# A layered mixture kernel on one core: one table of powers, another order in the routed stage, the last dense block by row tile, and matmuls of constants

## The chip, the core and the metric

The kernel runs on one core of a Trainium2 chip. A core has five engines that run their own instruction streams and wait for each other by semaphores: TensorE (PE: matmuls from SBUF into PSUM, with its weight loads PEld), VectorE (DVE), ScalarE (ACT), GpSimd (POOL) and SyncE (SP, which here only issues DMAs). The metric is the time of one execution on the device in microseconds; the median of three runs before the change is 1286.45.

## What is computed

Three layers, one behind the other, over 4 sequences of 768 tokens with 8 heads of 48 columns (3072 rows of 384):

```python
def _attn_ref(r, k, v, w, u):
    ...
    for t in range(S):
        kt, vt, rt = (k[:, :, t], v[:, :, t], r[:, :, t])
        cur = np.einsum('bhd,bhe->bhde', u[None] * kt, vt)
        y[:, :, t] = np.einsum('bhd,bhde->bhe', rt, state + cur)
        state = w[None, :, :, None] * state + np.einsum('bhd,bhe->bhde', kt, vt)

def _moe_ref(x, domain_probs, w1, w2):        # 4 experts of 1024, each over all rows
    p = domain_probs / (domain_probs.sum(-1, keepdims=True) + 1e-09)
    for e in range(E):
        h = np.maximum(x @ w1[e], 0.0)
        out += p[:, e:e + 1] * (h @ w2[e])

def _moe2_ref(x, w_gate, w1, w2):             # 8 experts of 1024, 384 rows each
    logits = x @ w_gate
    order = np.argsort(-logits.flatten())     # pairs of token and expert, largest first
    for idx in order:
        tok, e = (int(idx) // E, int(idx) % E)
        if assigned[tok] >= 0 or counts[e] >= cap:
            continue
        assigned[tok] = e
        counts[e] += 1
    for e in range(E):
        mask = assigned == e
        out[mask] = np.maximum(x[mask] @ w1[e], 0.0) @ w2[e]
```

## The kernel before

Every matrix product of the two mixtures is made of three (`three`, L1043 to L1047): each operand is split into a high part (`xs_hi`, `w_hi`, `h_hi`, made on ScalarE or GpSimd) and what that leaves (`xs_lo`, `w_lo`, `h_lo`, made on VectorE or GpSimd).

*Attention.* 24 chunks of 128 tokens, six to a sequence. With `w` to the power of the place in the chunk, the recurrence becomes products of matrices: VectorE scales the keys, `ks = rk * pow_k` (L598), and the receptances, `rs = rk * pow_r` (L603); TensorE multiplies them (`scores`, L997), VectorE copies the lower triangle over diagonals that ScalarE has laid out (`masked_scores`, L619), TensorE adds up the outputs (L1022, L1024, and with the state `st` L1029) and each chunk's share of the state (`summed`, L1006). VectorE adds that to the state (L652, `st_sum`), GpSimd decays it (L464, `st`), ScalarE and VectorE take the output apart into `xs_hi` and `xs_lo` (L342, L627). GpSimd also makes `ruk` (L431, L433, summed by VectorE in L609) and `kp` (L439). `pow_k` lies in SBUF, `pow_r` in PSUM; both come at the start from `w` by 6 squarings, scans and a reciprocal (L564 to L575). SyncE loads a chunk's `rk` and `rkv` three chunks ahead (`refill`) and slips in the first expert's eight weight tiles at chunks 6 to 13.

*Dense mixture.* 4 experts by 6 blocks of 512 rows: for each of 8 tiles of 128 hidden columns a first product (`up`), the split of the result, and a second product (`down`) for each of four row tiles; then VectorE adds the block to `x_tok` (L693). Tables for the routed stage are made on VectorE between attention and dense stage (L662 to L679). Behind the last block: its sum, 12 transposes (L1090), two kinds of copies (L371, L732), 24 small matmuls for the logits of its rows (L1096); those of the other rows VectorE makes under the products (L721).

*Routed mixture.* Expert by expert, the one that has its full number of takers with the highest threshold comes first. VectorE and TensorE find that threshold in six rounds: VectorE compares the keys with candidates (`find`, L810), TensorE counts (`counts`, L1107), VectorE judges (L817), TensorE narrows (`narrowed`, L1121). `close` names the expert (`eids`, L831, for which SyncE loads its weights) and keeps what is `left` (L833); `again` (L837 and `prefer`) updates the keys, `settle` with TensorE's `ties` decides equal keys, `remove` takes out the rows, `place` with TensorE's `ranks` gives each row its place, `spots` (L788) makes a one-hot matrix from which TensorE's `numbers` (L1145) gets the row numbers (`number`, L797). GpSimd then gathers these rows (L503) by the numbers, TensorE transposes them (L1155), and the products follow (`products`, in parts of three matmuls, so that the counts for the next expert lie between them, in an order written out by hand). GpSimd makes the low parts of the weight tiles (`weights`, L497), four ahead. At the end ScalarE copies the three row tiles out (L404) and GpSimd scatters them (L492).

## Time and profile before

| | us |
|---|---|
| three runs | 1286.11, 1286.45, 1291.55 |
| the profiled execution | 1285.54 (span of its instructions 1283.5, mean granted clock 0.964) |
| busy in the span: TensorE / VectorE / GpSimd / ScalarE | 1195.7 / 562.9 / 387.4 / 307.0 |
| moved by DMA | 81.25 MB, mean 63 GB/s |

In the rows further down, a timeline row is: start, duration, engine, line of the kernel, operation, what it writes and reads, and in brackets the time that its engine was idle before it and who ended that. Rows of several equal instructions are merged (x24). The granted clock is a share of TensorE's full speed: 1.00 is 2.4 GHz, 0.50 is 1.2 GHz. Stages on this time axis: attention 14 to 125, dense mixture 125 to 928, logits and first routing 928 to 978, routed products 978 to 1272, last scatter.

### The profile page before, as it was taken

Reading aid. Unit: us, or ns where it says so; the run is one execution under the profiler, and the core shown is the slowest. Engines: PE = TensorE matmul, PEld = TensorE weight load, DVE = VectorE, ACT = ScalarE, POOL = GpSimd, SP = SyncE. Lnnn points to the kernel's source line nnn. Section 1 sums busy time; section 2 is a strip of 40 time slices with the busy share of each in tenths; the row PEclk is TensorE's granted clock in tenths of the full one; section 3 lists DMA queues with packets and bytes.
Section 4 is the critical chain, followed back from the end, with each engine's and each line's share of the span. In section 5 each row is a group of like instructions: output and inputs, shape, how many; then the busy total and the mean of one; then the engine's idle time right before and its main releaser. Section 6 shows DMA issues by size and latency. Waiting matters only on the chain.

```text
span 1283.5 us, 22575 instructions
## 1 busy us (share of the span) xinstructions
PE 1195.7 (93%) x8490; PEld 1081.2 (84%) x8490; DVE 562.9 (44%) x1374; ACT 307.0 (24%) x665; POOL 387.4 (30%) x309
## 2 busy tenths in 40 slices
PE   4888999999999999999999999999947789999996
PEld 4777899999999999999999999999836678888996
DVE  8998222222222222222222237666664466666511
ACT  4776111111111111111111111111102133333451
POOL 5999200004300002500001700000004345565883
PEclk9999999999999999999999999999955789999998
DMA  6883200001100000200000100000012333343530
GB/s 249 309 300 112 82 0 0 0 1 49 50 0 0 0 0 25 74 0 0 0 0 0 37 37 25 25 24 10 15 60 83 117 105 99 116 135 92 168 104 31
DMA packets 28021, 81.25 MB, mean 63 GB/s; under 512 B 3664, under 2 KB 7120, under 8 KB 27856
## 3 DMA queue, kind: packets, MB, share of 16 engines
q1 hardware_dynamic: 24912, 71.32, 16.9%
q0 software_dynamic: 3072, 9.44, 2.2%
q8 instruction: 23, 0.38, 0.1%
q14 instruction: 14, 0.11, 0.0%
HBM read 71.31 MB, written 9.44 MB: 63 GB/s over the span
## 4 chain that ended last, share of the span: by engine, by line
PE 83%; DVE 9%; issue 5%; POOL 2%; DMA 0%; ACT 0%; DVEq 0%; SPq 0%; ACTq 0%; POOLq 0%
PE ps L1045 26%; PE ps L1047 25%; PE ps L1046 25%; PE ps L1107 2%; DVE att L619 1%; DVE rs L603 1%; DVE ks L598 1%; DVE xs L627 1%; POOL w_lo L497 1%; PE ps L1121 1%; PE ps L1155 1%; PE ps L997 0%; DVE at_least L810 0%; POOL xg L503 0%; DVE st_sum L652 0%
## 5 line engine op out<-in xcount | busy, mean ns | idle before, releaser
L684 DVE SCALAR_TENSOR_TENSOR h_lo<-ps,h_hi 128x512 fp32r<-128x512 f32 x192 | 132.6, 691 | 473.9 <-ACT h_hi L368 473.7
L1045 PE MATMUL ps<-w_hi,h_hi 128*128 128x384 f32 x960 | 329.1, 343 | 1.2 <-DVE h_lo L684 1.2
L1047 PE MATMUL ps<-w_hi,h_lo 128*128 128x384 f32 x960 | 324.0, 337 | 0.0
L1046 PE MATMUL ps<-w_lo,h_hi 128*128 128x384 f32 x960 | 323.2, 337 | 0.0
L1045 PE MATMUL ps<-xs,w_hi 128*128 (+1 forms) x768 | 298.1, 388 | 9.3 <-POOL w_lo L497 6.4
L1047 PE MATMUL ps<-xs,w_lo 128*128 (+1 forms) x768 | 295.4, 385 | 0.0
L1046 PE MATMUL ps<-xs,w_hi 128*128 (+1 forms) x768 | 295.1, 384 | 0.0
L368 ACT ACTIVATE h_hi<-ps 128x512 fp32r<-128x512 f32 x192 | 115.2, 600 | 680.3 <-PE ps L1047 680.3
L497 POOL TENSOR_TENSOR w_lo<-w_raw,w_hi 128x768 fp32r<-128x768 f32 x64 | 116.0, 1835 | 284.2 <-ACT w_hi L377 283.8
L423 POOL TENSOR_TENSOR w_hi<-w_raw,zero_t 128x768 fp32r<-128x768 f32 x26 | 38.2, 1468 | 515.4 <-PE ps L1047 515.4
L1045 PEld LDWEIGHTS ps<-w_hi,h_hi 128*128 128x128 f32 x960 | 181.0, 189 | 8.5 <-issue 1.6
L1046 PEld LDWEIGHTS ps<-w_lo,h_hi 128*128 128x128 f32 x960 | 181.2, 189 | 6.1
L1047 PEld LDWEIGHTS ps<-w_hi,h_lo 128*128 128x128 f32 x960 | 180.9, 188 | 0.0
L1045 PEld LDWEIGHTS ps<-xs,w_hi 128*128 128x128 f32 x768 | 147.0, 191 | 30.0 <-POOL w_lo L497 6.5
L1047 PEld LDWEIGHTS ps<-xs,w_lo 128*128 128x128 f32 x768 | 147.3, 192 | 22.9
L1046 PEld LDWEIGHTS ps<-xs,w_hi 128*128 128x128 f32 x768 | 147.5, 192 | 19.4
L721 DVE SCALAR_TENSOR_TENSOR terms<-x_tok,wg_b 128x384 f32<-128x384 f32 x160 | 79.4, 551 | 0.0
L392 ACT ACTIVATE h_hi<-ps 128x384 fp32r<-128x384 f32 x64 | 31.5, 492 | 164.0 <-PE ps L1047 164.0
L324 ACT ACTIVATE att<-cf,own 128x128 f32<-128x128 f32 x192 | 58.7, 388 | 29.1 <-DVE own L609 29.1
L377 ACT ACTIVATE w_hi<-w_raw 128x768 fp32r<-128x768 f32 x64 | 53.7, 839 | 30.4 <-DMA w_raw<-experts 30.2
L754 DVE SCALAR_TENSOR_TENSOR h_lo<-ps,h_hi 128x384 fp32r<-128x384 f32 x64 | 35.3, 553 | 58.0 <-ACT h_hi L392 57.3
L693 DVE SCALAR_TENSOR_TENSOR x_tok<-ps,p_n,x_tok 128x384 f32 x68 | 37.3, 610 | 42.3 <-PE ps L1047 42.3
(159 smaller groups left out, 1003.4 us busy)
## 6 DMA issues: line engine op xcount, KB each, us to landing
w_raw<-experts SPq DMA_DIRECT2D x96, 384.0 KB, 3.4
rkv<-rkv_tok SPq DMA_DIRECT2D x24, 576.0 KB, 5.5
rk<-rk_t SPq DMA_DIRECT2D x24, 512.0 KB, 4.4
x_rows<-x_tok SPq DMA_DIRECT2D x6, 768.0 KB, 3.5
wg_b<-w_gate_rows SPq DMA_DIRECT2D x1, 1536.0 KB, 6.3
xg<-x_rows,idx POOLq DMA_INDIRECT x24, 3.2
out<-yo,idx POOLq DMA_INDIRECT x24, 2.6
u_b<-u_rows SPq DMA_DIRECT2D x1, 192.0 KB, 2.8
```

The lines of the kernel that those rows point to most:

```text
L324: d = eng.activation(att[:, b, h % 2, h // 2, :], ident, ACT.Copy, scale=own[:, b, h:h + 1])
L368: eng.activation(h_hi[:, f % SLOTS, :], ps[:, 4 + f % SLOTS, :], ACT.Relu).then_inc(b_hi, 1)
L377: eng.activation(w_hi[:, f, :], w_raw[:, f, :], ACT.Copy).then_inc(m_wh, 1)
L423: eng.tensor_tensor(w_hi[:, f, :], w_raw[:, f, :], zero_t[:].to_broadcast([P, 2 * DM]), ALU.add).then_inc(w_h, 1)
L497: eng.tensor_tensor(w_lo[:, f, :], w_raw[:, f, :], w_hi[:, f, :].bitcast(fp32), ALU.subtract).then_inc(w_ok, 1)
L684: eng.scalar_tensor_tensor(out=h_lo[:, f % SLOTS, :], in0=ps[:, 4 + f % SLOTS, :], scalar=0.0, in1=h_hi[:, f % SLOTS, :].bitcast(fp32), op ...
L693: eng.scalar_tensor_tensor(out=here, in0=ps[:, t, 0:DM], scalar=p_flat[:, bass.ds(n * TPB + t, 1)], in1=here, op0=ALU.mult, op1=ALU.add).t ...
L721: last = eng.scalar_tensor_tensor(out=terms[:, half, i, :], in0=x_tok[:, bass.ds(tb * TPB + (t - TPB), 1), :].rearrange("p a d -> p (a d)" ...
L754: eng.scalar_tensor_tensor(out=h_lo[:, f % SLOTS, 0:CAP], in0=ps[:, 4 + f % SLOTS, 0:CAP], scalar=0.0, in1=h_hi[:, f % SLOTS, 0:CAP].bitca ...
L1045: eng.matmul(out, a_hi, b_hi_, start=first, stop=False)
L1046: eng.matmul(out, a_hi, b_lo_, start=False, stop=False)
L1047: return eng.matmul(out, a_lo, b_hi_, start=False, stop=last)
```

## The change

1. *One table of powers.* VectorE scans `w` up to the 64th power only, copies it into the upper half of one PSUM table and its reciprocals, backwards, into the lower half. `rs` reads this table forwards and `ks` backwards; only a copy for the transposed powers stays in SBUF. The reference point of a chunk is thus its middle.
2. *State.* At a sequence's first chunk `st_sum` is a copy, and its last chunk makes no `kp`, no sum and no `st` (`NS` is 5).
3. *Loads.* `refill` leaves out the padding rows of `rk` (two transfers of 48 partitions); `rkv` goes ahead of `rk` at the start; the first expert's weights come at every second chunk from 6 to 20.
4. *Into the dense stage.* The first product needs only the chunk before the last; shares of the domains (`shares`) are made before the last `xs_lo`, the tables (`tables`) behind the first block's `h_lo`. ScalarE waits for one second product less from the third tile on.
5. *Last dense block.* `ending`: the last two tiles' second products go row tile by row tile, with its sum, transposes, copy and logits behind each.
6. *Routed order.* For the first expert `settle`, `place` and `spots` come ahead of `again` and `remove`, and the numbers go inside `again`; the first gather comes ahead of the weights, the rows after two of them, and all eight weight tiles of the first expert come ahead of the second gather. `left` lies in PSUM and `own_t` of the last expert reads PSUM; `low_part` 6 goes into `close`. The last scatter goes row tile by row tile.
7. *Matmuls of constants.* `keep_busy(n)`: n matmuls of 512 bf16 columns into an unused bank, at five places of the first routing, 53 in all.

```diff
-            for f in range(FT):
-                refill(1 + f // NC, f % NC)
-                eng.dma_start(w_raw[:, f, :], experts[f]).then_inc(w_in[f], 16)
...
-                load(rk, rk_t, g + SLOTS, c % SLOTS, a_rk)
+                for lo, _ in HEADS:
+                    eng.dma_start(rk[lo:lo + D, c % SLOTS, :, :], rk_t[g + SLOTS, lo:lo + D, :, :]).then_inc(a_rk[c % SLOTS], 16)
...
+            for g in range(NC, TILES - SLOTS):
+                refill(g // NC, g % NC)
+                if (g - NC) % 2 == 0:
+                    f = (g - NC) // 2
+                    eng.dma_start(w_raw[:, f, :], experts[f]).then_inc(w_in[f], 16)
...
-                    eng.wait_ge(b_l2, k0 + (f + 2))
+                    eng.wait_ge(b_l2, k0 + (f + (2 if f < 2 else 1)))
...
-                weights(s, LOOK)
-                weights(s, LOOK + 1)
+                ahead = FT if s == 0 else LOOK + 2
+                for f in range(LOOK, ahead):
+                    weights(s, f)
                 if s + 1 < E2:
                     gather(s + 1, [(p_tk, 2 * s + 1)])
...
-            for f in range(LOOK):
-                weights(0, f)
             gather(0, [])
+            weights(0, 0)
+            weights(0, 1)
             for c in range(KC):
                 rows(0, c)
+            for f in range(2, LOOK):
+                weights(0, f)
...
-            scatter(E2 - 1, 2 * E2 - 1)
+            then_dma((p_tk, 2 * E2 - 1))
+            for b in range(QB):
+                eng.wait_ge(m_y, (E2 - 1) * QB + QB + (b + 1))
+                put(E2 - 1, b)
...
-            step(eng.reciprocal(sq[:, 1, :], sq[:, 0, :]))
-            for _ in range(6):
-                step(eng.tensor_tensor(sq[:, 1, :], sq[:, 1, :], sq[:, 1, :], ALU.mult))
-            step(eng.tensor_copy(pow_r[:, :, 0:1], sq[:, 1, :].unsqueeze(2)))
             for a in range(PAIRS):
-                scan = eng.tensor_tensor_scan(pow_r[:, a, 1:CH], sq[:, 0, a:a + 1].to_broadcast([P, CH - 1]), zeros_f[:, 0:CH - 1],
-                                              sq[:, 1, a:a + 1], ALU.mult, ALU.add)
+                scan = eng.tensor_tensor_scan(steps_w[:, a, 1:CH // 2 + 1], sq[:, 0, a:a + 1].to_broadcast([P, CH // 2]), zeros_f[:, 0:CH // 2],
+                                              1.0, ALU.mult, ALU.add)
             step(scan)
-            step(eng.tensor_tensor(pow_k[:], pow_r, sq[:, 0, :].unsqueeze(2).to_broadcast([P, PAIRS, CH]), ALU.mult))
-            step(eng.tensor_copy(sq[:, 3, :], pow_k[:, :, CH - 1]))
-            eng.reciprocal(pow_k[:], pow_k[:]).then_inc(a_pk, 1)
+            eng.tensor_copy(powers[:, :, CH // 2:CH], steps_w[:, :, 0:CH // 2])
+            step(eng.reciprocal(powers[:, :, 0:CH // 2][:, :, ::-1], steps_w[:, :, 1:CH // 2 + 1]))
+            eng.tensor_copy(pow_ks[:], pow_k).then_inc(a_pk, 1)
...
-                eng.tensor_tensor(flat(ks[:, par]), rk[:, slot, 1, :], flat(pow_k[:]), ALU.mult).then_inc(a_ks, 1)
+                eng.tensor_tensor(ks[:, par], by_pair(rk[:, slot, 1, :]), pow_k, ALU.mult).then_inc(a_ks, 1)
...
+                    if c < NS:
+                        added = ps[:, 6, 0:DM].rearrange("p (a e) -> p a e", a=PAIRS)
...
+                        if c == 0:
+                            eng.tensor_copy(st_sum[:], added).then_inc(a_sm, 1)
+                        else:
+                            eng.tensor_tensor(st_sum[:], st[:], added, ALU.add).then_inc(a_sm, 1)
...
+                    if last and c == NC - 2:
+                        shares()
...
             close(0)
-            again()
             settle(0)
-            remove()
             place(0)
             spots(0, TILES)
+            again(lambda: number(0))
+            remove()
             find(1, 0)
             judge(1, 0)
-            number(0)
...
-                step(eng.scalar_tensor_tensor(out=left[:], in0=om[:], scalar=-float(E2), in1=left[:], op0=ALU.add, op1=ALU.add))
+                step(eng.scalar_tensor_tensor(out=left, in0=om[:], scalar=-float(E2), in1=left, op0=ALU.add, op1=ALU.add))
...
+                    if f == 1:
+                        eng.wait_ge(a_lo, TILES + 2)
...
+                rows(0)
+                rows(1)
+                turn(0)
+                rows(2)
+                turn(1)
+                rows(3)
+                logits(0)
+                turn(2)
+                logits(1)
+                turn(3)
+                logits(2)
+                logits(3)
...
-            eng.wait_ge(a_lo, TILES + 2)
+            eng.wait_ge(a_lo, TILES + 1)
...
+            def keep_busy(n):
+
+                for _ in range(n):
+                    eng.matmul(ps[:, 5, :], upper_b, cb[:, 0:512], start=True, stop=True)
...
+            keep_busy(16)
             for t in range(STEPS):
                 counts(0, t)
                 narrowed(0, t)
+            keep_busy(5)
             ties(0)
+            keep_busy(3)
             ranks(0)
+            keep_busy(18)
             numbers(0)
-            for t in range(3):
+            keep_busy(11)
+            for t in range(2):
                 counts(1, t)
                 narrowed(1, t)
             for c in range(KC):
                 gathered(0, c)
+            counts(1, 2)
+            narrowed(1, 2)
...
-            products(E2 - 1, 0, 2 * FT * KC)
+            products(E2 - 1, 0, KC * (2 * FT - 2))
+            for b in range(QB):
+                down_part(E2 - 1, FT - 2, b)
+                down_part(E2 - 1, FT - 1, b)
```

The three places where the order moves most, engine by engine, as the built programs have it (lines are those of each version).

VectorE, first expert, behind `left`; before (`keys` to `pref` are `again`, the next three `settle`, then `remove`):

```order
L833 SCALAR_TENSOR_TENSOR left<-om,left 128x1
L837 TENSOR_TENSOR keys<-keys,ps 128x192
L759 TENSOR_REDUCE ps<-keys 128x24
L760 TENSOR_TENSOR val<-keys,ps 128x192
L761 TENSOR_TENSOR val<-val,ps 128x192
L762 TENSOR_REDUCE ps<-val 128x24
L763 TENSOR_TENSOR pref<-val,ps 128x192
L839 TENSOR_TENSOR ps<-ps,taken 128x24
L844 SCALAR_TENSOR_TENSOR ps<-ps,flags 128x24
L845 TENSOR_TENSOR own_t<-ps,flags 128x24
L846 SCALAR_TENSOR_TENSOR cum<-ps,own_t 128x24
L850 SCALAR_TENSOR_TENSOR taken<-own_t,ps 128x24
```

and after (`own_t` and `cum` end `settle`, `pos` to `rhs` are `place`, `onehot` is `spots`, then `again` begins; the numbers, `idx`, stand third in it):

```order
L886 TENSOR_TENSOR own_t<-ps,flags 128x24
L887 SCALAR_TENSOR_TENSOR cum<-ps,own_t 128x24
L816 SCALAR_TENSOR_TENSOR pos<-ps,own_t 128x24
L817 TENSOR_SCALAR ps<-pos 128x24
L818 TENSOR_SCALAR ps<-pos 128x24
L819 SCALAR_TENSOR_TENSOR blk<-pos,ps 128x24
L820 SCALAR_TENSOR_TENSOR ps<-blk,ps 128x24
L822 SCALAR_TENSOR_TENSOR rhs<-blk,ps 128x24x2 x3
L827 TENSOR_TENSOR onehot<-ps,cb 128x3072
L878 TENSOR_TENSOR keys<-keys,ps 128x192
L796 TENSOR_REDUCE ps<-keys 128x24
L836 TENSOR_REDUCE idx<-ps 128x3
```

Six instructions of `again` and those of `remove` moved from before the one-hot matrix to behind it, and the numbers from behind the next find into `again`.

GpSimd at the start of the routed stage (`xg` is the gather, `w_lo` the low part of a weight tile, `xs` the low part of the rows); before:

```order
L497 TENSOR_TENSOR w_lo<-w_raw,w_hi 128x768 x4
L486 TENSOR_TENSOR tick<-zero_t 128x1
L503 DMA xg<-x_rows,idx 128x384 x3
L508 TENSOR_TENSOR xs<-xf,xs 128x384 x3
L497 TENSOR_TENSOR w_lo<-w_raw,w_hi 128x768 x2
L486 TENSOR_TENSOR tick<-zero_t 128x1
L503 DMA xg<-x_rows,idx 128x384 x3
L497 TENSOR_TENSOR w_lo<-w_raw,w_hi 128x768 x6
```

and after:

```order
L495 TENSOR_TENSOR tick<-zero_t 128x1
L515 DMA xg<-x_rows,idx 128x384 x3
L509 TENSOR_TENSOR w_lo<-w_raw,w_hi 128x768 x2
L520 TENSOR_TENSOR xs<-xf,xs 128x384 x3
L509 TENSOR_TENSOR w_lo<-w_raw,w_hi 128x768 x6
L495 TENSOR_TENSOR tick<-zero_t 128x1
L515 DMA xg<-x_rows,idx 128x384 x3
L509 TENSOR_TENSOR w_lo<-w_raw,w_hi 128x768 x4
L520 TENSOR_TENSOR xs<-xf,xs 128x384 x3
```

The first gather moved ahead of the weight tiles, and the second one from behind the sixth of the first expert's eight to behind the eighth.

TensorE from the end of the first expert's last round to the second expert's first count (`cb` are the matmuls of constants); before:

```order
L1126 MATMUL ps<-okays,units 128x8
L1132 MATMUL ps<-flags,cb 128x24
L1133 MATMUL ps<-cum,cb 128x24
L1134 MATMUL ps<-above,cb 128x24
L1139 MATMUL ps<-own_t,cb 128x24
L1140 MATMUL ps<-cum,cb 128x24
L1145 MATMUL ps<-rhs,onehot 128x6 x24
L1107 MATMUL ps<-pref,at_least 63x8 x24
```

and after:

```order
L1206 MATMUL ps<-okays,units 128x8
L1179 MATMUL ps<-cb 128x512 x5
L1212 MATMUL ps<-flags,cb 128x24
L1213 MATMUL ps<-cum,cb 128x24
L1214 MATMUL ps<-above,cb 128x24
L1179 MATMUL ps<-cb 128x512 x3
L1219 MATMUL ps<-own_t,cb 128x24
L1220 MATMUL ps<-cum,cb 128x24
L1179 MATMUL ps<-cb 128x512 x18
L1225 MATMUL ps<-rhs,onehot 128x6 x24
L1179 MATMUL ps<-cb 128x512 x11
L1187 MATMUL ps<-pref,at_least 63x8 x24
```

Between the same instructions stand 5, 3, 18 and 11 matmuls of constants.

## Rows read from the trace of the kernel before

**Rows 1.** The page: chain by engine (part 4); granted clock (part 2).

```profile
PE 83%; DVE 9%; issue 5%; POOL 2%; DMA 0%; ACT 0%; DVEq 0%; SPq 0%; ACTq 0%; POOLq 0%
...
PEclk9999999999999999999999999999955789999998
```

**Rows 2.** Timeline, VectorE: start us, us, engine, line, operation, out<-in.

```profile
4.58 0.18 DVE L564 RECIPROCAL sq<-sq 128x4 f32<-128x4 f32 x1 [0.80 <-DVE left L558]
...
6.18 2.81 DVE L569 TENSOR_TENSOR_SCAN ps<-sq,zeros_f 128x127 f32<-128x127 f32 x4
...
9.95 3.35 DVE L575 RECIPROCAL pow_k<-pow_k 128x512 f32<-128x512 f32 x1
```

**Rows 3.** Two lines (ns min/median/max); busy us in 27 us (columns: rows 7).

```profile
L598 DVE TENSOR_TENSOR ks<-rk,pow_k x21: 783/1261/1354, 26.4 to 114.0; 128x512 f32<-128x512 f32 x21
...
L603 DVE TENSOR_TENSOR rs<-rk,ps x20: 673/673/676, 27.7 to 110.7; 128x512 f32<-128x512 f32 x20
...
58.00:85.00 27.00, 23.19 (x488) 20.38 (x480) 27.00 (x51) 19.99 (x70) 26.53 (x25) 1.00 0.94 336
```

**Rows 4.** Timeline: the `rs` of chunk 4 and that of chunk 23.

```profile
31.63 0.68 DVE L603 TENSOR_TENSOR rs<-rk,ps 128x512 f32<-128x512 f32 x1
...
115.17 0.68 DVE L603 TENSOR_TENSOR rs<-rk,ps 128x512 f32<-128x512 f32 x1
```

**Rows 5.** Timeline, TensorE: the first product of the dense stage, its first second-layer product.

```profile
125.44 0.49 PE L1045 MATMUL ps<-xs,w_hi 128*128 x1 [1.62 <-DVE xs L627]
...
133.00 0.44 PE L1045 MATMUL ps<-w_hi,h_hi 128*128 128x384 f32 x1 [1.17 <-DVE h_lo L684]
```

**Rows 6.** Timeline behind the last dense block: transposes, logits, their copy.

```profile
930.16 1.53 PE L1090 MATMUL ps<-cf,x_tok 128*128 128x128 f32 x12 [2.44 <-DVE x_tok L693]
...
932.38 2.85 PE L1096 MATMUL ps<-wg,x_t 128*128 128x8 f32 x24 [0.69 <-ACT x_t L371]
...
935.34 0.19 DVE L735 COPY keys<-ps 128x32 f32<-128x32 f32 x1 [3.35 <-PE ps L1096]
```

**Rows 7.** Stretches: us; busy PE, PEld, DVE, ACT, POOL; clock, DMA share, GB/s.

```profile
920.00:925.00 5.00, 5.00 (x29) 4.74 (x28) 3.38 (x11) 0.61 (x2) 0.00 (x0) 1.00 0.00 0
...
935.00:940.00 5.00, 0.69 (x12) 0.60 (x12) 4.32 (x13) 0.00 (x0) 0.00 (x0) 0.55 0.01 2
...
985.00:990.00 5.00, 5.00 (x49) 4.00 (x49) 1.65 (x5) 1.22 (x2) 2.42 (x2) 0.50 0.00 0
```

**Rows 8.** Timeline: first expert's `again`, one-hot matrix, numbers; first routed product.

```profile
956.47 0.35 DVE L837 TENSOR_TENSOR keys<-keys,ps 128x192 f32<-128x192 f32 x1
...
962.14 3.35 DVE L788 TENSOR_TENSOR onehot<-ps,cb 128x3072 bf16<-128x3072 f32 x1
...
968.18 0.15 DVE L797 TENSOR_REDUCE idx<-ps 128x3 int32<-128x6 f32 x1
...
977.89 0.66 PE L1045 MATMUL ps<-xs,w_hi 128*128 128x384 f32 x1 [0.85 <-POOL xs L508]
```

**Rows 9.** Timeline, TensorE: behind the seventh weight tile; counts for the third expert.

```profile
1014.64 0.69 PE L1045 MATMUL ps<-xs,w_hi 128*128 128x384 f32 x1 [6.41 <-POOL w_lo L497]
...
1028.69 0.94 PE L1107 MATMUL ps<-pref,at_least 128*63 128x8 bf16 x24
...
1034.94 0.76 PE L1107 MATMUL ps<-pref,at_least 128*32 128x8 bf16 x24
```

**Rows 10.** `left`; waits on `h_lo` 1050-1190 (us, times, longest); a rank's wait.

```profile
1073.08 1.19 DVE L833 SCALAR_TENSOR_TENSOR left<-om,left 128x1 f32<-128x1 f32 x1
...
PE ps L1155 <- DVE h_lo L754: 3.6, 3, 1.2
...
1201.82 0.19 PE L1139 MATMUL ps<-own_t,cb 128*128 128x24 bf16 x1 [0.74 <-DVE cum L962]
```

**Rows 11.** Timeline: the last product, the last scatter.

```profile
1271.52 0.34 PE L1047 MATMUL ps<-w_hi,h_lo 128*128 128x384 f32 x1
...
1276.54 0.97 POOL L492 DMA_INDIRECT out<-yo,idx  x1 [0.30 <-issue]
```

More of the change, by code:

```diff
@@ L115, in layered_mixture_kernel @@
         ones_f = new("ones_f", [P, TILES])
-        left = new("left", [P, 1])
         pos = new("pos", [P, TILES])
@@ L725, in logits @@
                     last.then_inc(l_dv, 1)
-                low_parts(tb + before, logits)
-                add(tb + before, tb)
-            for c in range(1, KC, 2):
-                eng.wait_ge(l_ps, c + 1)
-                eng.tensor_copy(x2_t[:, c, :], ps[:, c, :]).then_inc(l_ev[1], 1)
+                low_parts(tb + before, logits, final)
+                add(tb + before, tb, final)
+                if final:
+                    logits(FT - 1)
+            with eng.Fori(1, NTB - 1) as tb:
+                last_expert(tb)
+            last_expert(NTB - 1, True)
             eng.wait_ge(l_dv, 2 + FT * (NTB - 1))
@@ L1060, in up, with down_rows @@
                     m.then_inc(b_l1, 1)
+                def down_rows(f, t):
+                    here = slice(t * P, (t + 1) * P)
+                    return three(ps[:, t, 0:DM], h_hi[:, f % SLOTS, here], h_lo[:, f % SLOTS, here],
+                                 w_hi[:, f, DM:2 * DM], w_lo[:, f, DM:2 * DM], f == 0, f == FT - 1)
                 def down(f):
@@ L1066, in down @@
                     for t in range(TPB):
-                        here = slice(t * P, (t + 1) * P)
-                        m = three(ps[:, t, 0:DM], h_hi[:, f % SLOTS, here], h_lo[:, f % SLOTS, here],
-                                  w_hi[:, f, DM:2 * DM], w_lo[:, f, DM:2 * DM], f == 0, f == FT - 1)
+                        m = down_rows(f, t)
                     m.then_inc(b_l2, 1)
```

243 lines of the change are left out of this document (143 added, 100 removed).

## The prediction, made before the change was run

> **What bounds the kernel now.** I read the page's shares first: the chain that ended last is 83% TensorE, 9% VectorE and 5% "issue" [rows 1]. Most of the span is matmul time that this change leaves alone; what can move lies where TensorE waits or runs at its lower clock. The clock line shows the second: full everywhere except four slices from about 930 to 1060 us and the last ones [rows 1]. Then the timelines, stage by stage.
>
> In the attention stage (14 to 125 us) VectorE never rests: 27.00 busy in 27 us, beside GpSimd 26.53, TensorE 23.19 and ScalarE 19.99 [rows 3]. A chunk takes (115.17 - 31.63) / 19 = 4.40 us [rows 4]. In it one instruction stands out: the product `ks`, with both inputs in SBUF, takes 1.26 us in the middle case, while `rs`, of the same shape with one input in PSUM, always takes 0.67 [rows 3]. GpSimd works beside both; only `ks` is held up. The dense stage (133 to 927) is TensorE without a gap. The routed stage begins serially, and there the rest is found.
>
> **The parts, with their prices**, against the profiled execution's own 1285.5 us (span 1283.5); the median of the three runs, 1286.45, is 0.9 above it.
>
> *Tables of powers.* The old ones run on VectorE from 4.58 to 13.30, and the first `ks` follows [rows 2]. New: four scans of 64 columns instead of 127 (2.81 falls to 1.4), a copy of 256 elements (half of `rs`: 0.3), a reciprocal of 256 (3.35 falls to 1.7), a copy of 512 (0.7), hand-overs 0.3: 4.4 instead of 8.7. Gain **4.3**, bounds 3 and 4.6. What is late next is GpSimd's product of chunk 0, which waits only for the first load and leaves some 1 us.
>
> *The chunk loop.* `ks` now reads the powers from PSUM, so I price it as `rs`: 1.26 - 0.67 = 0.59 less. The sum at a sequence's last chunk goes (three quarters of `rs`, 0.5, once in six chunks: 0.09). VectorE alone would then need 4.40 - 0.68 = 3.72. The others, scaled from 27 us to a chunk: TensorE 23.19 / 27 x 4.40 = 3.8; GpSimd 4.3, less what `ks` held it up (as much again, 0.5) and less two of its 24 products a sequence (0.3): 3.5. So three engines end within 0.3 us of each other, and each will wait for the others at some point. I take 3.83, midway between 3.72 and a chunk that loses 0.2 in hand-overs: 0.57 x 19 = **10.8**. Bounds: 13, and 5.7 if the chunk stays at 4.1. The four chunks ahead of these start while TensorE is slow to follow: **1** (0 to 2.4, that is 4 x 0.59). `ks` reads its powers backwards, and no row here shows an operand read so; that is the first rival.
>
> The Trainium skill (SBUF — State Buffer, Who interferes with whom) says that a VectorE instruction with at most one SBUF input does not contend with GpSimd at all; the steady 0.67 of `rs` [rows 3] agrees. By that rule alone the chunk would be VectorE's 3.72, 2 us more gain than I take.
>
> The loads: from 58 to 85 us the transfers ran at 336 GB/s with their engines 0.94 busy [rows 3]. The change drops the padding of `rk` (512 KB to 384 KB a chunk) and spreads the first weights over 15 chunks instead of 8: per chunk 0.98 and some 0.2 MB, at 3.83 us 307 GB/s. That fits if two transfers of 48 rows go at the pace of one of 128. The Trainium skill (DMA: Bandwidth & Descriptors, Rules for kernel authors) speaks against it: use 128 partitions, and do not split by partition halves, since the parts queue behind each other. What that would do here is the second rival.
>
> *Into the dense stage.* The first product waits 1.62 us for the last `xs` [rows 5]; after, it needs only the chunk before and starts at 123.8. The first second-layer product starts at 133.00, waiting 1.17 for an `h_lo` that stood behind the tables [rows 5]; the tables now go between later `h_lo`, where VectorE has little to do. Then TensorE's own three tiles end last: 27 products of 0.23 (512 columns, at the pace of [rows 7]) from 123.8, 130.1. Gain **2.7** (1.5 to 3, since ScalarE's first `h_hi` stands behind the weights' copies).
>
> *Last dense block.* From the end of its products (930.16 - 2.44 = 927.72) to the copy of the logits at 935.34 it takes 7.6 us, one thing after another: sums, twelve transposes in 1.53, copies, logits in 2.85 [rows 6]. By row tile, the first sums and transposes go under the products. Behind the last product remain 0.7 for the last sum, 0.4 transposes each for tiles 2 and 3, 0.7 logits for each of four tiles, partly in the waits: some 3.7; and 0.6 of earlier transposes now stand between the products. Gain 7.6 - 4.3 = **3.3** (2 to 4).
>
> *First expert's rows.* VectorE's order changes: `again` (from 956.47) and `remove` go behind `spots` (962.14), and the numbers come inside `again` instead of behind the next find (968.18) [rows 8]. That is 3.5 us earlier to the one-hot matrix, less 0.8 that the constants cost; numbers near 964. GpSimd now gathers first and splits two weight tiles before the rows instead of four. The rows land near 971, TensorE takes them after the second count, and the first routed product moves from 977.89 [rows 8] to about 974.7. Gain **3.2** (1 to 4.5). The find for the second expert starts 1.4 us later; TensorE's order, which had its fourth count wait behind two products, hides it.
>
> *Matmuls of constants.* 53 of 512 columns. At full clock 29 matmuls of 384 columns start in 5 us, one in 0.17 [rows 7], so a constant one costs 0.23, at half 0.46. The first 16 fill 3.7 us of a wait of 4.2, the preparation of the keys; without that cover, at half clock, the first count is 3 late. The next 8 will find the clock at half: it fell at 935 to 940, after 2.44 us of idleness and 2.85 us of 8-column logits [rows 6, 7], and the count rounds are of that kind. They delay ties and ranks by the 0.8 above. The 18 and the 11 fit their gaps, the making of the one-hot matrix and `again`, if the clock rises in them. But behind the 11 come 8 us of counts before the first product, so I expect half clock there again: gain **0**, bounds -3 and +6.
>
> *The wait of the seventh weight tile.* GpSimd's last two low parts stand behind the second gather; TensorE waits 6.41 us until 1014.64 [rows 9] and is then at half clock. From 1008.23, where it stopped, to the count at 1028.69 is 20.5 us; two rounds at full clock behind that take 1034.94 - 1028.69 = 6.25 [rows 9]. After, all weights come first and the clock stays: three rounds at 3.1, the transposes 1.6, less 0.9 of the first count already done: 10.1. Gain **10.4**, bounds 5 and 11. Late next is the gather itself, whose rows land just as TensorE arrives.
>
> *Later rounds.* `left` with both inputs in SBUF takes 1.19 us; a neighbour of that size in the chain takes under 0.2. Behind it TensorE waits three times, 1.2 each [rows 10]. With `left` in PSUM: **3.1**. Its like, `own_t`, makes TensorE wait 0.74 [rows 10]: **0.7**. *End.* TensorE ends at 1271.86 and the last of three scatters starts at 1276.54, 4.7 later [rows 11]. By row tile two copies and one scatter run under the products, and the last starts 1.2 behind: **3.5** (2.5 to 4).
>
> Sum: 4.3 + 10.8 + 1 + 2.7 + 3.3 + 3.2 + 0 + 10.4 + 3.1 + 0.7 + 3.5 = 43.0. 1285.5 - 43.0 = 1242.5; with half of the distance to the median, **1243**.
>
> **Rivals.**
> - *Backward reading is slow (slower than before).* Place: `ks` in each chunk. For: no row shows such an operand, and a 512-element instruction can take 3.35 us, as the reciprocal does [rows 2]. Against: `rs`, its like, takes 0.67. The gains outside the loop are 31 us, so over 24 chunks it decides once `ks` costs 1.26 + 31 / 24 = 2.6 us. At 3.35, 2.1 more a chunk: 1285.5 - 31 + 50 = 1304.
> - *The loads bind, or the loop falls short.* If each 48-row transfer takes what a whole one takes, a chunk moves the time of 1.6 MB, at 357 GB/s (336 / 0.94) 4.6 us: the loop gains nothing, 1255. Midway, or with three engines in each other's way, 1249 to 1253. For: 0.94 busy [rows 3]. Against: rows of the same size, fewer bytes.
> - *The freed wait turns into another.* The gather lands when TensorE comes; if that or a fresh fall of the clock keeps 5 of the 10.4: 1248.
> - *The clock holds into the first products* (the constants do what they are for). Then the second expert's first rounds, at half clock before, run at the later rounds' pace: 5 to 6 us, 1237. The Trainium skill (TensorE: Matmul & The Clock Gate, Part 1) has sustained matmuls release the clock, which is this case. Against: from 985 to 990 the engine is busy 5.00 of 5 us and the clock still half, counts lying between its products [rows 7]. That the constants change nothing is my forecast.
>
> **How the numbers follow.** Forecast 0.52; loads or loop short 0.20; another wait 0.12; clock holds 0.13; backward reading 0.03. The forecast's own bounds give about 1237 to 1249. Reaching to the clock's case below and into the loop's case above, I give 1232 to 1254; outside stay the worst of the loop's case and backward reading. Faster by over 0.5% (below 1280, about what a measurement here can tell from no change) is all but the last case: 0.96; same 0.01; slower 0.03.
>
> **What would show it.** `ks` at 0.67 in all chunks, and two `rs` 3.8 to 3.9 apart; first `ks` near 9.4; no gap on TensorE ahead of the seventh weight tile; the first routed product some 10 us behind the numbers; the waits for `h_lo` in the later rounds gone; the last scatter under 2 us behind the last product. The forecast is wrong if `rs` stay over 4.1 apart, if the second expert's count rounds still take 4.5 us behind a new gap, or if the constants delay ties or numbers by more than 2 us.

## The result, and where the time went

The changed kernel takes 1256.4 us (median; 1287.4 for the kernel before beside it): ratio 0.9746, 95% interval 0.9712 to 0.978. One of the four executions behind this median took 6527 us, where the other three took 1253.6 to 1257.4; the ratio leaves it out. Measured again later, in five rounds on another occasion, it was 1253.5 against 1286.3: 0.977, interval 0.973 to 0.981. So it is about 2.4% faster, some 31 to 33 us; the prediction said 43, 1243 us, with 1254 as its upper end.

The profiled execution of the changed kernel took 1255.3 us (span 1253.1), 30.3 less than the 1285.5 of before. Part 4 of its page, the chain by engine, and the clock line of part 2:

```profile
PE 84%; DVE 6%; POOL 4%; DMA 3%; issue 2%; SPq 0%; DVEq 0%; ACT 0%; POOLq 0%; ACTq 0%
...
PEclk9999999999999999999999999999996889999999
```

Against [rows 1], VectorE (6% for 9) and "issue" (2 for 5) have less of the chain; GpSimd has 4% where it had 2, and transfers 3% where they had none. That is the first sign. The same landmarks in both traces, as differences between neighbouring ones, give each term of the sum. The last column is for an experiment told below, `x_whole_again`, the changed kernel with one of its edits taken back:

| stretch | predicted gain | changed kernel | x_whole_again |
|---|---|---|---|
| start to the first `rs` (tables) | 4.3 | 5.1 | 5.1 |
| to the `rs` of chunk 4 | 1 | -0.3 | -0.2 |
| to the `rs` of chunk 23 (19 chunks) | 10.8 | **-2.5** | 9.1 |
| to the first second-layer product | 2.7 | 2.2 | 2.2 |
| to the copy of the logits | 3.3 | 3.6 | 3.6 |
| to the first routed product | 3.2 | 2.3 | 2.1 |
| to the third expert's first count | 0 | 1.5 | -0.3 |
| to its fourth count | 10.4 | 10.0 | 10.0 |
| to the last product | 3.8 | 5.1 | 5.3 |
| to the last scatter | 3.5 | 3.3 | 3.3 |
| sum | 43.0 | 30.3 | 40.2 |

One line is far off, the chunk loop, by 13.3 us; of the others none is off by more than 1.5, and together they are 0.6 off, since their errors cancel. Here is the loop in the changed kernel: `ks` between chunk 4 and the end (ns minimum, median, maximum), the two `rs` of [rows 4], and the stretch of [rows 3] (busy PE, PEld, DVE, ACT, POOL, clock, DMA share, GB/s):

```profile
L610 DVE TENSOR_TENSOR ks<-rk,ps x20: 666/678/690, 26.2 to 112.2; 128x512 f32<-128x512 f32 x20
...
26.82 0.67 DVE L615 TENSOR_TENSOR rs<-rk,ps 128x512 f32<-128x512 f32 x1
...
112.84 0.68 DVE L615 TENSOR_TENSOR rs<-rk,ps 128x512 f32<-128x512 f32 x1
...
58.00:85.00 27.00, 21.46 (x445) 18.12 (x445) 22.49 (x47) 18.57 (x65) 21.01 (x22) 1.00 1.01 258
```

`ks` is at 0.68 in every chunk, as wanted, and the chunk still takes (112.84 - 26.82) / 19 = 4.53 us, more than the 4.40 of before. VectorE is no longer full (22.49 of 27), nor is anyone else but the DMA engines: 1.01 busy, and moving 258 GB/s where they moved 336 at 0.94. Who waits is read from the waits of the stretch 30 to 125 us (total, times, longest):

```profile
POOL ruk L440 <- DMA rkv<-rkv_tok: 16.2, 14, 3.3
...
DVE own L621 <- POOL ruk L442: 11.6, 9, 1.7
```

GpSimd waits for `rkv` 14 times; before it was 0.7 us in two times. VectorE waits for the `ruk` that GpSimd makes of it. Yet it was not `rkv` that the change had touched: its transfers stand in the same queue as those of `rk`. The issues from 30 to 110 us (KB each, median us to landing), first of the kernel before, then of the changed one:

```profile
rkv<-rkv_tok SPq DMA_DIRECT2D x17, 576.0 KB, 6.1
rk<-rk_t SPq DMA_DIRECT2D x17, 512.0 KB, 4.5
```

```profile
rkv<-rkv_tok SPq DMA_DIRECT2D x16, 576.0 KB, 8.6
rk<-rk_t SPq DMA_DIRECT2D x32, 192.0 KB, 5.3
```

A transfer of 192 KB now lands later than one of 512 KB did, and the whole transfers of `rkv`, which the change left alone in the loop, land later too.

The packets in the trace say where the time goes (one packet moves one row; mean times from 30 to 110 us). Before, a row of `rk` (4 KB) and a row of `rkv` (4.5 KB) take 199 ns each; in the changed kernel they take 267 and 277. So the 96 rows of `rk` keep the DMA engines as long as its 128 rows did (96 x 267 ns is 25.6 us of one engine's time, 128 x 199 ns is 25.5), and the 128 rows of `rkv` cost 35.5 in place of 25.5. Leaving out rows of `rk` saved nothing there, and most of what was lost was lost on `rkv`.

Early in the loop, while the loads still have a lead (the first weight tile is issued at 36.53), the spacing shows what the loop would do without this: the `rs` of chunks 4 to 7 stand at 26.82, 30.66, 34.52 and 38.36, 3.85 apart, with VectorE full (13.00 of 13):

```profile
25.00:38.00 13.00, 13.00 (x283) 11.64 (x284) 13.00 (x28) 11.04 (x38) 12.13 (x13) 1.00 0.91 252
```

The next 12 us, with weight tiles in the queue, have VectorE at 8.88 of 12 and the DMA engines at 1.01. (The expectation of the first experiment says that the data of these chunks lay in SBUF before; they came in part transfers, but ahead of their use.)

### The profile page after: what moved, and what is told of

It is laid out like the page before. It is cut to its first block, busy times and chain, and to the rows that moved or that the text cites. A ratio compares the mean times of both kernels' runs of the same rounds, so it can differ in the third digit from the quotient of the medians.

```text
span 1253.1 us, 22630 instructions
## 1 busy us (share of the span) xinstructions
PE 1197.2 (96%) x8508; PEld 1074.4 (86%) x8511; DVE 538.0 (43%) x1361; ACT 306.7 (24%) x667; POOL 372.4 (30%) x302
## 4 chain that ended last, share of the span: by engine, by line
PE 84%; DVE 6%; POOL 4%; DMA 3%; issue 2%; SPq 0%; DVEq 0%; ACT 0%; POOLq 0%; ACTq 0%
PE ps L1085 26%; PE ps L1087 25%; PE ps L1086 25%; DMA rkv<-rkv_tok 3%; PE ps L1187 3%; POOL w_lo L509 1%; PE ps L1201 1%; PE ps L1179 1%; DVE at_least L849 1%; PE ps L1235 1%; DVE att L631 1%; POOL ruk L440 0%; POOL out L498 0%; DVE rs L615 0%; PE ps L1035 0%
## 5 line engine op out<-in xcount | busy, mean ns | idle before, releaser
L1085 PE MATMUL ps<-xs,w_hi 128*128 (+2 forms) x768 | 296.3, 386 | 0.9 <-POOL w_lo L434 0.5
L1087 PE MATMUL ps<-xs,w_lo 128*128 (+2 forms) x768 | 294.0, 383 | 0.0
L1086 PE MATMUL ps<-xs,w_hi 128*128 (+2 forms) x768 | 293.6, 382 | 0.0
L1085 PEld LDWEIGHTS ps<-xs,w_hi 128*128 128x128 f32 x768 | 145.9, 190 | 21.4 <-issue 1.9
L495 POOL TENSOR_TENSOR tick<-zero_t 128x1 f32<-128x1 f32 x16 | 3.1, 193 | 251.4 <-DVE idx L836 227.0
L725 DVE SCALAR_TENSOR_TENSOR x_tok<-ps,p_n,x_tok 128x384 f32 (+1 forms) x68 | 37.6, 612 | 78.6 <-PE ps L1087 78.6
```

What stands on the lines that cost most here:

```text
L725: eng.scalar_tensor_tensor(out=here, in0=ps[:, t, 0:DM], scalar=p_flat[:, bass.ds(n * TPB + t, 1)], in1=here, op0=ALU.mult, op1=ALU.add).t ...
L1085: eng.matmul(out, a_hi, b_hi_, start=first, stop=False)
L1086: eng.matmul(out, a_hi, b_lo_, start=False, stop=False)
L1087: return eng.matmul(out, a_lo, b_hi_, start=False, stop=last)
```

## The experiments

**What makes the loads slow.** Four kernels on one chip. The first takes the split of the refill back:

```diff
-                for lo, _ in HEADS:
-                    eng.dma_start(rk[lo:lo + D, c % SLOTS, :, :], rk_t[g + SLOTS, lo:lo + D, :, :]).then_inc(a_rk[c % SLOTS], 16)
+                load(rk, rk_t, g + SLOTS, c % SLOTS, a_rk)
...
-                eng.wait_ge(a_rk[slot], (n * (NC // SLOTS) + c // SLOTS) * 32 + 16)
+                eng.wait_ge(a_rk[slot], (n * (NC // SLOTS) + c // SLOTS) * 16 + 16)
```

> The changed kernel with one edit taken back: a refill of rk is again one transfer of all 128 rows (512 KB) in place of two of 48 rows (384 KB in all). Theory narrow: a transfer that covers few of the 128 rows of SBUF takes as long as a whole one, so the two cost more than the bytes they save. Then the loop runs at the 3.86 us a chunk that it shows between chunks 4 and 7 of the changed kernel, whose data lay in SBUF before: from 26.8 to about 100.2 instead of 112.8, 12.7 us less, 1243 to 1245. Theory bytes: the weight tiles spread over 15 chunks and the sheer bytes hold the loop; then 0.13 MB more a chunk at 258 GB/s is 0.5 us more, 5.0 a chunk and 1265. Theory order: it is the order of the waits on SyncE's queue; then the chunk stays at 4.53 and the time at 1256.

The second keeps two transfers, of 64 rows each; the third has one of 112 rows; the fourth is the kernel before with the split alone:

```diff
-                    eng.dma_start(rk[lo:lo + D, c % SLOTS, :, :], rk_t[g + SLOTS, lo:lo + D, :, :]).then_inc(a_rk[c % SLOTS], 16)
+                    eng.dma_start(rk[lo:lo + 64, c % SLOTS, :, :], rk_t[g + SLOTS, lo:lo + 64, :, :]).then_inc(a_rk[c % SLOTS], 16)
```

> The changed kernel, its two transfers of a refill of rk made 64 rows each (512 KB in all). Theory narrow, if what counts is that a transfer covers only a part of the rows: as slow as with 48 rows or slower, 4.5 to 5.0 us a chunk. Theory narrow, if what counts is the number 48: as fast as the whole one, 3.9 a chunk. Theory bytes: 5.0 a chunk, the same as one whole transfer.

```diff
-                for lo, _ in HEADS:
-                    eng.dma_start(rk[lo:lo + D, c % SLOTS, :, :], rk_t[g + SLOTS, lo:lo + D, :, :]).then_inc(a_rk[c % SLOTS], 16)
+                eng.dma_start(rk[0:64 + D, c % SLOTS, :, :], rk_t[g + SLOTS, 0:64 + D, :, :]).then_inc(a_rk[c % SLOTS], 16)
...
```

> The changed kernel with one transfer of rows 0 to 111 for a refill of rk (448 KB). Theory narrow: nearly the whole transfer's pace, 3.9 us a chunk, since 7 of 8 rows are covered. If a number of rows other than 128 is what is slow, 4.3 or more.

```diff
-                load(rk, rk_t, g + SLOTS, c % SLOTS, a_rk)
+                for lo in (0, 64):
+                    eng.dma_start(rk[lo:lo + D, c % SLOTS, :, :], rk_t[g + SLOTS, lo:lo + D, :, :]).then_inc(a_rk[c % SLOTS], 16)
...
```

The wait of `ks` for `rk`, not shown, counts one transfer in the third kernel and two in the fourth.

> The kernel before with nothing but the split: a refill of rk as two transfers of 48 rows. Theory narrow: the loads now bind the kernel before too, its chunk goes from 4.40 to 4.5 or more in the stretch with a weight tile in each chunk, and the time rises by 1 to 6 us. Theories bytes and order: fewer bytes, so the chunk stays at VectorE's 4.40 and the time at 1286.

A fifth, run later, cuts the 512 KB in two along the row, so that both parts still cover 128 rows:

```diff
-                for lo, _ in HEADS:
-                    eng.dma_start(rk[lo:lo + D, c % SLOTS, :, :], rk_t[g + SLOTS, lo:lo + D, :, :]).then_inc(a_rk[c % SLOTS], 16)
+                for i in range(2):
+                    eng.dma_start(rk[:, c % SLOTS, i, :], rk_t[g + SLOTS, :, i, :]).then_inc(a_rk[c % SLOTS], 16)
```

> The changed kernel with the same 512 KB for a refill of rk in two transfers as in x_two64, but cut the other way: each covers all 128 rows, one with the half for rs, one with the half for ks (2 KB a row). Theory rows (a transfer is slow when it does not cover all 128 rows): as the whole transfer, 3.9 to 4.0 us a chunk. Theory pieces (two transfers cost more than one, whatever they cover): near the 5.2 of x_two64, at least 4.3.

The stretch from 58 to 85 us again (columns as above), in the order `x_whole`, `x_two_columns`, `x_rows112`, `x_two64`, `x_before_split`, one fence each:

```profile
58.00:85.00 27.00, 25.25 (x548) 21.55 (x536) 26.72 (x56) 22.16 (x77) 24.55 (x25) 1.00 0.93 331
```

```profile
58.00:85.00 27.00, 25.17 (x548) 21.61 (x544) 26.24 (x55) 21.67 (x76) 24.64 (x26) 1.00 0.92 325
```

```profile
58.00:85.00 27.00, 24.43 (x444) 21.30 (x436) 22.03 (x46) 17.94 (x64) 21.41 (x22) 0.87 1.03 272
```

```profile
58.00:85.00 27.00, 20.36 (x380) 16.70 (x383) 20.05 (x43) 16.76 (x59) 18.23 (x19) 0.94 0.97 249
```

```profile
58.00:85.00 27.00, 21.96 (x444) 18.29 (x436) 26.50 (x46) 18.59 (x65) 21.40 (x23) 1.00 1.01 280
```

Read the last two numbers of each. With all 128 rows in each transfer, in one piece or two, 325 to 331 GB/s at 0.92 or 0.93; with fewer rows, 249 to 280 at 0.97 to 1.03. Of the versions of the changed kernel, only the first two have VectorE nearly full again. GpSimd's wait for `rkv` from 30 to 125 us, first in `x_whole`, then in `x_two64`, against 16.2 in the changed kernel:

```profile
POOL ruk L439 <- DMA rkv<-rkv_tok: 3.0, 5, 1.0
```

```profile
POOL ruk L440 <- DMA rkv<-rkv_tok: 28.8, 17, 3.5
```

The chunk, from the `rs` of chunk 4 to that of chunk 23, and the mean time of a row of `rkv`, whose transfers are the same in all of them:

| kernel | rk refill | us a chunk | a row of `rkv`, ns | time |
|---|---|---|---|---|
| `x_whole` | 1 x 128 rows, 512 KB | (101.28 - 26.35) / 19 = 3.94 | 193 | 1246.5 (3 rounds) |
| `x_two_columns` | 2 x 128 rows, 512 KB | (101.44 - 27.04) / 19 = 3.92 | 202 | 1241.9 (one) |
| `x_rows112` | 1 x 112 rows, 448 KB | (112.69 - 27.26) / 19 = 4.50 | 277 | 1261.3 (one) |
| changed kernel | 2 x 48 rows, 384 KB | 4.53 | 277 | 1256.4 |
| `x_two64` | 2 x 64 rows, 512 KB | (127.19 - 27.84) / 19 = 5.23 | 278 | 1267.6 (one) |
| `x_before_split` | 2 x 48 rows, 384 KB | (119.73 - 32.15) / 19 = 4.61 | 247 | 1284.3 (one) |

Theory bytes falls: the most bytes give the shortest chunk, and 512 KB give 3.92 or 5.23 by how they are cut. Theory order falls: the waits on the queue are the same in `x_two64` and `x_two_columns`. What counts, in the cases tried, is whether each transfer covers all 128 rows. But "half of the rows, half the pace" is too simple: 112 rows in one transfer are as slow as 48 in two, which was not what I expected of it (3.9). And it is not only the part transfer that is slow: beside it the rows of `rkv`, in whole transfers, take 247 to 278 ns in place of 193 to 202. What the part and the whole transfers get in each other's way at, no run shows.

The kernel before, with the split, turns slower in the loop too (4.40 to 4.61), but not by leaving VectorE idle (26.50 of 27 busy). From 58 to 85 us GpSimd waits 5.1 us for `rkv`, where it had waited for nothing, and `ks`, with both inputs in SBUF, takes 1.47 us in the mean where it took 1.25:

```profile
L599 DVE TENSOR_TENSOR ks<-rk,pow_k 128x512 f32<-128x512 f32 x6 | 8.8, 1466 | 0.0
```

How the one leads to the other is not shown. The kernel's single time shows nothing of the loss, where 1 to 6 us more were expected: 4.5 us lost by the first dense product (129.98 against 125.44) came back in the routed stage, where the clock returned 11.9 us behind the first product and not 19.0, of which the experiments on the constants tell more.

The changed kernel and `x_whole`'s were then run once more, five rounds beside each other:

> The changed kernel once more, unedited, beside the next one on the same chip: 1254 to 1258, chunks 4.5 apart. How far its runs lie apart tells how much the clock of the first routed expert, which rose 7 to 19 us behind its first product in the profiles so far, moves the time: theory clock, up to 6 us between runs whose loops are alike.

> The changed kernel with whole refills of rk, the same as x_whole, beside the unedited one on the same chip: 8 to 12 us less than that, 1244 to 1248.

1253.5 (runs from 1248.0 to 1264.0; 0.977, interval 0.973 to 0.981) and 1245.6 (1240.2 to 1250.5; 0.9695, interval 0.9665 to 0.9726). So whole refills are worth 8 to 10 us, and that version beats both kernels. In this profile of the unedited kernel, the fastest of its runs (1248.0), the chunk took (105.84 - 26.18) / 19 = 4.19 us, not the 4.5 that was expected, and the same stretch shows 282 GB/s:

```profile
58.00:85.00 27.00, 24.32 (x475) 21.07 (x478) 24.87 (x51) 20.35 (x71) 23.46 (x24) 0.94 1.02 282
```

The pace of the part transfers is thus not the same in all executions (258 there, 282 here, the DMA engines full in both; a row of `rkv` 277 ns and 255), and the loop's share of the gain is 11 us in one pair of profiles and 5 in the other. The four profiles of the loop with whole refills (`x_whole`, `x_whole_again` and the two kernels on constants below, which have the same loop) show 330 to 345 GB/s and 3.82 to 3.94 us a chunk.

**The powers in PSUM.** In the version with whole refills, `ks` reads a copy of the powers in SBUF:

```diff
             eng.tensor_copy(pow_ks[:], pow_k).then_inc(a_pk, 1)
+            eng.wait_ge(a_pk, 1)
...
-                eng.tensor_tensor(ks[:, par], by_pair(rk[:, slot, 1, :]), pow_k, ALU.mult).then_inc(a_ks, 1)
+                eng.tensor_tensor(ks[:, par], by_pair(rk[:, slot, 1, :]), pow_ks[:], ALU.mult).then_inc(a_ks, 1)
```

> The whole-transfer kernel (x_whole), but ks reads the powers from a copy in SBUF, forwards, as in the kernel before. Theory contention (the step in the prediction): ks goes back from 0.68 to 1.26 us beside GpSimd, a chunk from 3.94 to about 4.45, the loop ends 10 us later, about 1256. Rival, the gain came from the new tables, the last chunk's dropped work or the order of the loads: ks long, but the chunk stays under 4.1 and the time under 1249.

```profile
L610 DVE TENSOR_TENSOR ks<-rk,pow_ks x20: 777/1250/1511, 27.1 to 108.6; 128x512 f32<-128x512 f32 x20
...
27.80 0.67 DVE L615 TENSOR_TENSOR rs<-rk,ps 128x512 f32<-128x512 f32 x1
...
109.80 0.67 DVE L615 TENSOR_TENSOR rs<-rk,ps 128x512 f32<-128x512 f32 x1
```

`ks` is back at 1.25 in the middle case, and a chunk at (109.80 - 27.80) / 19 = 4.32. The step of the prediction holds, at 0.38 to 0.50 us a chunk (4.32 less the 3.94 to 3.82 of the four profiles) and not the 0.59 of its price. The 0.08 that is left of what the loop gains with whole refills (4.40 to 4.32) was put down to the dropped work; no run shows it by itself. One time, 1252.3, between the two theories' figures.

**The constants.** From the version with whole refills all five calls are taken away; in another, ten matmuls are added:

```diff
-            keep_busy(16)
...
-            keep_busy(5)
...
-            keep_busy(3)
...
-            keep_busy(18)
...
-            keep_busy(11)
```

> The whole-transfer kernel without any of the 53 matmuls of constants. Forecast of the prediction (they change nothing): numbers some 0.8 us earlier, the clock at half from the count rounds on and through the first products either way, 1244 to 1248 as x_whole. Theory clock: they bring the clock back sooner. In the profile of the changed kernel it was full from 951 to 962 and again 12.0 us behind the first routed product, in the kernel before 19.1 behind it; without them half clock to 19 behind, 3 to 6 us more, 1248 to 1252.

```diff
-            keep_busy(11)
+            keep_busy(19)
             for t in range(2):
                 counts(1, t)
                 narrowed(1, t)
+                if t == 0:
+                    keep_busy(2)
```

> The whole-transfer kernel with 10 more matmuls of constants: 19 in place of 11 behind the first expert's numbers, which fill TensorE's wait of 1.83 us ahead of the second expert's first count, and 2 between that count round and the next. Theory clock: the clock then stays full into the first routed products, where it was half for 16 us in the profile of x_whole; up to 8 us less, 1238 to 1240. Forecast of the prediction (the counts bring it down whatever stands before them): half clock behind the counts again, and the same time as x_whole or up to 1 us more.

1247.2 without (ratio 0.9729, interval 0.9685 to 0.9773), 1245.6 with ten more (0.969, 0.9662 to 0.9717), 1246.5 and 1245.6 as they were. No difference that can be told. They cost nothing either: from the copy of the logits to the numbers it is 945.01 - 916.62 = 28.4 us without them and 944.00 - 915.69 = 28.3 with them.

What they were in a place to change is the clock ahead of and behind the first routed product. In the changed kernel (columns as above) it was still at half when the 18 constants began (949.80), full from 952 on, and half again where the products lie between counts:

```profile
952.00:957.00 5.00, 4.93 (x45) 2.56 (x45) 4.55 (x8) 3.11 (x4) 0.50 (x2) 1.00 0.97 333
970.00:975.00 5.00, 5.00 (x44) 4.17 (x44) 1.63 (x5) 1.22 (x2) 3.65 (x3) 0.50 0.00 0
```

That second row is the like of the third in [rows 7]. How long it stays so is another matter. The 20 us from the first routed product on: first the kernel before, then without constants, then with ten more:

```profile
977.89:997.89 20.00, 20.00 (x132) 17.00 (x133) 8.33 (x34) 3.98 (x7) 5.42 (x4) 0.52 0.11 32
```

```profile
957.06:977.06 20.00, 19.63 (x157) 17.11 (x156) 12.53 (x50) 5.33 (x10) 12.21 (x8) 0.81 0.17 55
```

```profile
953.92:973.92 20.00, 20.00 (x133) 17.15 (x132) 10.38 (x37) 3.67 (x6) 10.37 (x7) 0.52 0.08 24
```

The mean granted clock is 0.52, 0.81 and 0.52: in these three executions the kernel with the most constants came back to full clock no sooner than the kernel before, and the one without any came back first. In two profiles of one and the same version (`x_whole`, `x_whole_again`) it is 0.59 and 0.58, in `x_two_columns`, whose program is the same from the attention stage on, 0.81. From the first routed product to the third expert's fourth count the same work takes 44.6, 41.1 and 36.3 us in these three, 36.3 without constants and 43.7 with more. Up to 8 us of a run's time is decided there, and by none of these edits. What decides it was not found.

**The seventh weight tile alone.** The kernel before, with this one change:

```diff
-                weights(s, LOOK)
-                weights(s, LOOK + 1)
+                ahead = FT if isinstance(s, int) and s == 0 else LOOK + 2
+                for f in range(LOOK, ahead):
+                    weights(s, f)
...
-                for f in range(LOOK + 2, FT):
+                for f in range(ahead, FT):
```

> The kernel before with one edit: in the first routed expert GpSimd splits all its weight tiles ahead of the second gather. Theory of the prediction: the wait of 6.41 us for the seventh tile's low part goes and the clock stays up, so from the third expert's first count to its fourth it takes about 11 us in place of 21.4, 10.4 us gained, 1275 to 1277. Rival, the freed wait turns into another or the clock falls afresh: 5 us gained, 1280 to 1282.

The third expert's first and fourth count, and the clock between them:

```profile
1008.96 1.40 PE L1108 MATMUL ps<-pref,at_least 128*63 128x8 bf16 x24
...
1024.05 0.94 PE L1108 MATMUL ps<-pref,at_least 128*63 128x8 bf16 x24
...
1009.00:1024.00 15.00, 15.00 (x117) 12.56 (x116) 5.79 (x17) 2.24 (x4) 8.40 (x7) 0.54 0.14 40
```

TensorE does not idle in it at all (15.00 of 15), so the wait of [rows 9] is gone. But it takes 15.1 us, at a clock of 0.54, where 21.4 stood before (1007.29 to 1028.69, at 0.60): 6.3 gained, the size of the wait. In the changed kernel the same stretch takes 11.4 us (995.33 to 1006.73) at 0.85, in the profile without constants 10.0 (983.39 to 993.40) at 1.00, in `x_whole` 15.2 at 0.55. So of the 10.4 of the prediction the wait, some 6.3, is sure, and up to 5.1 hang on the clock. The clock moves the stretch without this edit too: in `x_before_split`, with the wait of 6.41 still in it, it took 18.0 us at 0.72. One time, 1280.8, the rival's figure; but the kernel before, beside it, took 1280.8 to 1287.5, so the time alone proves nothing.

## Why the prediction was wrong, step by step

*The loads: the step that failed.* The prediction took it that 307 GB/s "fits if two transfers of 48 rows go at the pace of one of 128", and argued from rows of the same size and fewer bytes. No row of the trace showed a transfer of fewer than 128 rows of such a size; it was an assumption in the form of a condition. What the runs showed in its place: 4.53 us a chunk where 3.83 was forecast, the DMA engines full at 258 GB/s, 3.94 again with whole refills. The rival beside it had the place and nearly the figures: 4.6 us a chunk, no gain in the loop, 1255. Measured were 4.53 and 1256.4. It had 0.20, for its far and its near case together, and the range ended at 1254, under the rival's own price. But its mechanism is not what the packets show, and its nearness is in part luck: the two transfers of 48 rows did not keep the engines twice as long as a whole one but as long as one (25.6 us of one engine's time against 25.5), and most of the loss came on rows of `rkv`; and its 1.6 MB leave out the weights' 0.2, with which its own sum gives about 5.1 us.

The Trainium skill (DMA: Bandwidth & Descriptors, Rules for kernel authors), named there as speaking against, was right in both halves: all 128 partitions, and no split by partition halves; `x_two64` is the plainest case, 5.23 us a chunk for the bytes that take 3.94 whole. The Trainium skill (SBUF — State Buffer, Door 1: The DMA port swizzle) says that pace goes by how many of 16 ports the rows of a transfer reach, rows 0 to 63 reaching half. That agrees in direction with 64 and 48 rows (249 and 258 GB/s). By its formula 112 rows reach all 16, and they were slow too (272 GB/s), so this rule alone does not explain what was measured. Why 112 rows are slow, and why whole transfers of `rkv` slow down beside part ones, stays open.

*The loop without that.* 3.82 to 3.94 us in four profiles against the 3.83 forecast: 8.6 to 11.0 of the 10.8. Of this, `ks` brings 0.38 to 0.50 a chunk, not 0.59; that the engines next in line are close, as the prediction said, fits, and the size was off, not the mechanism. `ks` reads backwards at 0.68: the first rival is out. The Trainium skill's rule (SBUF — State Buffer, Who interferes with whom) is that a VectorE instruction with one SBUF input at most does not contend with GpSimd, unless it runs in one of VectorE's two-port modes. For `ks` it holds: 0.666 to 0.690 in twenty chunks, 0.777 to 1.511 with the powers in SBUF. The prediction left out the exception; the copies of `w_end`, below, have one SBUF input and were held up.

*Tables and first chunks.* 5.1 against 4.3: the four scans took 0.84 us, where half of the old 2.81 was counted. The 1 us of the first four chunks was -0.3. Its upper bound, 4 x 0.59, took `ks` at 1.26 in all four; in chunks 1 to 4 it took 0.67, 1.39, 1.35 and 0.78 before, so 1.5 us was there to gain. VectorE's waits for TensorE and ScalarE took 0.3 of that (2.1 us against 1.7), and the two copies of `w_end` took 1.4: before they ran in a pause of GpSimd, now beside its `ruk` and `kp`. First the kernel before, then the changed one:

```profile
20.19 0.54 DVE L582 COPY w_end<-sq 48x192 f32<-48x192 f32 x2
```

```profile
10.72 1.96 DVE L594 COPY w_end<-sq 48x192 f32<-48x192 f32 x2
```

*Into the dense stage, last block, end.* 2.2, 3.6 and 3.3 against 2.7, 3.3 and 3.5. The last product of the changed kernel and its last scatter, 1.7 apart, where [rows 11] has 5.0:

```profile
1244.45 0.34 PE L1087 MATMUL ps<-w_hi,h_lo 128*128 128x384 f32 x1
...
1246.14 0.97 POOL L498 DMA_INDIRECT out<-yo,idx  x1 [0.30 <-issue]
```

*First expert's rows.* 2.3 against 3.2. The numbers came 4.4 us earlier as counted from the copy of the logits (the cost of 0.8 for constants, which the prediction had, is not there), but the first product lost 2.1 of it again:

```profile
955.62 0.17 DVE L836 TENSOR_REDUCE idx<-ps 128x3 int32<-128x6 f32 x1 [0.32 <-PE ps L1225]
...
963.97 2.18 PE L1235 MATMUL ps<-cf,xg 128*128 128x128 f32 x9
...
967.39 0.69 PE L1085 MATMUL ps<-xs,w_hi 128*128 128x384 f32 x1
```

The transposes wait for no transfer here; they follow the second expert's second count round, which started behind `again`. That the find starts later was in the prediction, but hidden by a count further on; it ends last already here.

*Constants.* Nothing, as forecast, and behind the counts the clock is at half when the products come, as forecast too; that it is the counts that bring it down was argued, and no run leaves them out. The rival of 0.13 did not happen by their doing.

*The wait of the seventh tile.* 10.0 against 10.4, and the rival "turns into another" was partly true all the same: the clock fell afresh at 996, behind a new wait of 1.30 for the second expert's one-hot matrix, but for some 4 us only:

```profile
993.47 0.76 PE L1225 MATMUL ps<-rhs,onehot 128*128 128x6 bf16 x24 [1.30 <-DVE onehot L827]
...
996.00:1001.00 5.00, 5.00 (x47) 4.03 (x44) 1.40 (x7) 1.17 (x2) 3.23 (x5) 0.66 0.29 78
```

In `x_whole` it fell there for 13 us, which is most of why its profiled run (1250.0) is 4.5 above that of `x_whole_again`. That the sum came out at 10.0 is luck of the clock; the sure part is 6.3.

*Later rounds.* 5.1 against 3.8. TensorE's three waits behind `h_lo` are 0.6 together and not 3.6, and the 0.74 of [rows 10] is gone; most of the rest is the clock, which came back 3.2 us into the third expert's products (1020.44 to 1023.7) and not 5.7 (1042.39 to 1048.1).

With whole refills the parts add up to 40.2 in one profile where 43.0 was forecast, and the time is 1245.6 to 1246.5, inside the range. So the transfers are what put the time outside it. The other terms are right as a sum, but in part because they are off in both directions: the first chunks by 1.3 one way, the later rounds by 1.3 the other.

## What to carry to other kernels

Saving bytes by leaving rows out of a transfer can make every transfer in the same queue slower: in this kernel 25% fewer bytes of `rk` cost 8 to 10 us, most of it in the transfers beside it, while cutting the same block along the row cost nothing. When the engines that compute are made faster in a stage whose DMA engines are already 0.9 busy, price the transfers first, and give a condition ("fits if") the weight of an unmeasured one: at least put the rival's own price inside the range. And where the clock comes back at another moment in each execution, a single run says nothing on an edit of a few us: compare such edits by the stretch they touch, or over many runs.

## What the runs showed of the hardware

- One transfer of rows 0 to 111 (448 KB) held the loop as much as two of 48 rows: 272 and 258 GB/s with the DMA engines full, against 325 to 331 at 0.92 to 0.93 for transfers of all 128 rows of the same 4 KB, also when cut to 2 KB a row.
- Part transfers in the queue made whole ones slow: a 4.5 KB row of the untouched `rkv` took 193 to 202 ns in the mean beside whole refills of `rk`, and 247 to 278 beside part ones.
- Part transfers went at 258 GB/s in one execution of the same program and at 282 in another; whole ones at 330 to 345 in four profiles of one loop.
- In a stretch of the same instructions TensorE's clock was at 0.52 to 0.81 in the mean over 20 us, from one profile to the next, with TensorE busy 19.6 us or more in each of those named above.
- A VectorE operand in PSUM read backwards cost nothing: 0.678 us, where `rs` reads forwards in 0.68.
- A copy with one SBUF input can be held up beside GpSimd: the two copies of `w_end` took 0.54 us together in a pause of GpSimd and 1.96 beside its work.
